# Three chunks of 768 tokens instead of four of 576, with the up operands in a ring of four places

**Profiler page.** The page is one execution under the profiler, slowest core; times in us unless marked ns, Lnnn a source line. Parts: engine busy times, 40 slices in busy tenths (PEclk is TensorE's granted clock), DMA queues, the critical chain, the costliest instruction groups (busy, mean ns, idle before and its releaser), DMA issues.

```text
span 1994.3 us, 40293 instructions
## 1 busy us (share of the span) xinstructions
PE 1935.8 (97%) x15096; PEld 1900.3 (95%) x15096; DVE 1592.8 (80%) x2347; ACT 894.3 (45%) x1683; POOL 644.3 (32%) x515
## 2 busy tenths in 40 slices
PE   8888999999889999999999999999999999999998
PEld 6678999999889999999999999999999999999998
DVE  6967887787877889888788878887788878887885
ACT  7765655564555443333324333333334333433334
POOL 5733333233223235323333233323323232323300
PEclk9899999999999999999999999999999999999999
DMA  9965666666886576666676666657666666766553
GB/s 236 304 216 186 216 205 205 203 228 213 289 287 200 190 253 209 220 218 228 190 236 221 206 211 222 230 189 238 206 224 208 222 211 207 234 202 231 184 185 96
DMA packets 123071, 431.64 MB, mean 216 GB/s; under 512 B 12928, under 2 KB 12928, under 8 KB 122880
## 3 DMA queue, kind: packets, MB, share of 16 engines
q1 hardware_dynamic: 122880, 429.07, 66.0%
HBM read 391.20 MB, written 37.82 MB: 215 GB/s over the span
## 4 chain that ended last, share of the span: by engine, by line
PE 82%; DVE 8%; issue 4%; ACT 3%; DMA 2%; POOL 1%; ACTq 0%; DVEq 0%; SPq 0%; POOLq 0%
PE ps L1224 26%; PE ps L1226 26%; PE ps L1228 26%; DMA scratch<-k_dram 1%; DVE hb L939 1%; PE ps L1186 1%; DVE ss L911 1%; DVE yacc L1007 1%; DVE hb L980 1%; DMA x_store<-pbx 1%; ACT ss L732 1%; PE ps L1212 1%; PE ps L1202 1%; ACT etmp L744 1%; DVE hb L918 1%
## 5 line engine op out<-in xcount | busy, mean ns | idle before, releaser
L1224 PE MATMUL ps<-ss,w2t 128*128 128x288 f32 x2240 | 664.5, 297 | 16.8 <-DVE yacc L1007 15.3
L1224 PE MATMUL ps<-xs,w1t 128*128 128x288 f32 x2240 | 662.9, 296 | 12.9 <-DVE hb L980 7.5
L1226 PE MATMUL ps<-ss,w2t 128*128 128x288 f32 x2240 | 667.7, 298 | 0.0
L1228 PE MATMUL ps<-ss,w2t 128*128 128x288 f32 x2240 | 665.4, 297 | 0.0
L732 ACT ACTIVATE ss<-hb 128x576 fp32r<-128x576 f32 x560 | 372.1, 682 | 649.5 <-DVE hb L987 309.4
L1226 PE MATMUL ps<-xs,w1t 128*128 128x288 f32 x2240 | 662.6, 296 | 0.0
L1228 PE MATMUL ps<-xs,w1t 128*128 128x288 f32 x2240 | 662.0, 296 | 0.0
L1007 DVE TENSOR_TENSOR yacc<-ps,yacc 128x576 f32<-128x576 f32 x528 | 398.1, 754 | 158.6 <-PE ps L1228 156.8
L911 DVE TENSOR_TENSOR ss<-hb,ss 128x576 fp32r<-128x576 f32 x560 | 421.0, 756 | 30.8 <-ACT ss L732 12.8
L1224 PEld LDWEIGHTS ps<-ss,w2t 128*128 128x128 f32 x2240 | 424.4, 189 | 20.8 <-DVE ss L911 17.6
L1224 PEld LDWEIGHTS ps<-xs,w1t 128*128 128x128 f32 x2240 | 423.4, 189 | 15.2 <-issue 15.1
(11 more groups left out here) (95 smaller groups left out, 1394.9 us busy)
## 6 DMA issues: line engine op xcount, KB each, us to landing
xs<-x_store SPq DMA_DIRECT2D x545, 576.0 KB, 3.8
wraw<-moe_w_dram SPq DMA_DIRECT2D x32, 1024.0 KB, 6.9
x_store<-pbx SPq DMA_DIRECT2D x31, 576.0 KB, 3.6
x_store<-xs SPq DMA_DIRECT2D x15, 576.0 KB, 3.7
pbx<-p_store SPq DMA_DIRECT2D x28, 288.0 KB, 4.2
x_store<-w2t SPq DMA_DIRECT2D x10, 576.0 KB, 4.7
scratch<-q_dram SPq DMA_DIRECT2D x16, 288.0 KB, 6.3
scratch<-k_dram SPq DMA_DIRECT2D x16, 288.0 KB, 7.9
```

The costliest lines, as they stand in the source:

```text
L1224: nc.tensor.matmul(bank, w_parts[:, step, 0, cols], hi, start=step in FRESH and kt == 0, stop=False, skip_group_check=True)
L1226: nc.tensor.matmul(bank, w_parts[:, step, 0, cols], lo, start=False, stop=False, skip_group_check=True)
L1228: last = nc.tensor.matmul(bank, w_parts[:, step, 1, cols], hi, start=False, stop=kt == 1, skip_group_check=True)
```

**Old kernel.**

- median of three runs: 1996.07 us
- profiled execution, its time: 1996.23 us
- its span, first to last instruction: 1994.3 us
- PE matmul, PE weight load busy: 1935.8 us (97%), 1900.3 us (95%)
- DVE, ACT, POOL busy: 1592.8 (80%), 894.3 (45%), 644.3 us (32%)
- mean granted clock of TensorE: 0.993
- DMA: 431.64 MB, mean 216 GB/s

**Computes.**

```python
scores = np.where(mask, scale * (q @ k.T), -1e9)      # mask: 0 <= i - j < 64
attn = exp(scores - max) / (sum + 1e-09); x = attn @ v
h = x @ w_in
x = np.where(h > 0.0, h, np.exp(np.minimum(h, 0.0)) - 1.0) @ w_out
logits = x @ w_gate
P = np.exp(logits - logits.max())
for _ in range(8):
    P /= P.sum(1, keepdims=True) + 1e-09
    P /= P.sum(0, keepdims=True) + 1e-09
    P *= N / E
for e in range(E):
    out += P[:, e:e + 1] * (np.maximum(x @ w1[e], 0.0) @ w2[e])
```

**Change tried.** There are three chunks of 768 tokens: 60 rounds, 12 of them in the dense layer, and matmuls of 384 columns in the dense products. All operations on quarters grow from 576 to 768 columns. `xs` shrinks to four places, used in turn: the operand of running step q = 7r + k lies in place q mod 4, and its load is issued when product q - 4 is done. Chunk 2 of the attention output is split in windows 1 and 2, and all three chunks of the dense layer's output in windows 11 to 15, each piece directly into the place where the up product reads it. Places in `w2t` (four) are used for chunk 1 and for steps 4 to 6 of chunk 0. `etmp` and a place for one sum lie in `pb`, and small attention tensors in the scratch space. POOL makes x sums during attention only. The gate moves: the maximum is taken two steps earlier, Sinkhorn steps come at every second step of windows 14 (step 6) to 16 (step 4), and P is stored in window 17 at step 1; `scale_y` stands in windows 17 to 19, and the loads of P for expert 1 are issued behind it. The weight work of a group is spread over three windows. The diff, cut:

```diff
-    CHUNKS = B
-    CT = S
+    CHUNKS = 3
+    CT = B * S // CHUNKS
...
+    RING = 4
...
+    GATE_WINDOW = FF_ROUNDS - CHUNKS + 2
+    for w, cc in [(1, 2)] + [(GATE_WINDOW + c, CHUNKS + c) for c in range(CHUNKS)]:
+        for at, step in ((3, 0), (4, 1), (5, 2), (6, 3)):
+            XPREP[w][at].append((cc, step))
+        for at, step in ((0, 4), (2, 5), (3, 6)):
+            XPREP[w + 1][at].append((cc, step))
+        XSUMS[w][4] = [(cc, 0), (cc, 1)]
+        XSUMS[w][5] = [(cc, 2), (cc, 3)]
+    for w in range(1, FF_ROUNDS + CHUNKS):
+
+        XPREP[w][3].sort()
+    POOL_SUMS = (0, 1)
+    DVE_SUMS = (2,) + tuple(range(CHUNKS, 2 * CHUNKS))
+    XORDER = [(cc, step) for cc in POOL_SUMS for step in IN_PLACE]
...
+    FIRST = tuple(range(CHUNKS)) + tuple(range(FF_ROUNDS, FF_ROUNDS + CHUNKS))
+
+    STAGED = [piece for piece in XORDER if piece[0] == 1 or piece[0] == 0 and piece[1] >= RING]
+    STAGES = 4
...
+    SINK_HOPS = [(MAX_WINDOW + (i + 3) // 4, 2 * ((i + 3) % 4)) for i in range(SINKHORN_STEPS)]
+    P_HOP = (SCALE_WINDOW - 2, 6)
...
-        xs = sb("xs", [P, STEPS, 2, QN], F32R)
+        xs = sb("xs", [P, RING, 2, QN], F32R)
...
+        def x_home(cc, k):
+            if (cc, k) in STAGED:
+                return stage[:, STAGED.index((cc, k)) % STAGES]
+            return xs[:, (STEPS * FIRST[cc] + k) % RING]
...
+        def wait_place(engine, q):
+
+            if q >= RING:
+                engine.wait_ge(c_done, q - RING + 1)
+                if is_direct(q - RING):
+                    wait_x_stored(engine, chunk_of(q - RING), (q - RING) % STEPS)
...
+        for cc in POOL_SUMS:
+            first = units_of(cc) + VALUE_LAG + 1
+            for at, step in zip((0, 1, 3, 5, 6, 8, 9), IN_PLACE):
+                ATT_X[first + at] = (cc, step)
+            for n, at in enumerate((2, 2, 3, 5)):
+                ATT_X_SUMS[first + at, n] = cc
...
+        COPIED = tuple(range(CHUNKS - 1)) + tuple(range(FF_ROUNDS, FF_ROUNDS + CHUNKS))
...
+            def load_xs(q):
+                if q >= ROUNDS * STEPS or is_direct(q):
                     return
-                c = r % CHUNKS
-                sp.wait_ge(c_done, STEPS * (r - 1) + step + 1)
-                if r <= CHUNKS and is_direct(r - 1, step):
-
-                    wait_x_stored(sp, r - 1, STEP_PIECE[step])
-                wait_x_stored(sp, c + (CHUNKS if r >= FF_ROUNDS else 0), STEP_PIECE[step])
-                sp.dma_start(xs[:, step].rearrange("p h n -> p (h n)").bitcast(F32),
-                             x_store[c + (CHUNKS if r >= FF_ROUNDS else 0), step]).then_inc(xs_loaded[step], 16)
-
-            def load_p(tile, e, c, done):
+                wait_place(sp, q)
+                cc, k = chunk_of(q), q % STEPS
+                wait_x_stored(sp, cc, k)
+                sp.dma_start(xs[:, q % RING].rearrange("p h n -> p (h n)").bitcast(F32), x_store[cc, k]) \
+                    .then_inc(xs_loaded[q % RING], 16)
...
+                    load_xs(STEPS * w + step + RING)
+
+                    for piece in XPREP[w][step - 1] if step > 0 else XPREP[w - 1][STEPS - 1] if w > 0 else ():
+                        store_x(*piece)
                     if step == 4 and c == 0 and g + 1 < GROUPS:
                         load_raw(g + 1, 0)
                     if step == 5 and c == 1 and g + 1 < GROUPS:
                         load_raw(g + 1, 1)
-                if w == SCALE_WINDOW - 1:
-                    for i in range(2):
-                        sp.wait_ge(p_placed, 1)
-                        sp.dma_start(p_store[i * TT:(i + 1) * TT, :], p_turned[:, i, :]).then_inc(p_stored, 16)
-                    sp.wait_ge(p_stored, 32)
-                    for c1 in range(CHUNKS):
-                        load_p(pb[:, c1, :], 1, c1, pb_loaded[c1])
-                        if c1 < 2:
-                            load_p(etmp[:, c1, :], 0, c1, p0_loaded[c1])
-                if SCALE_WINDOW <= w < SCALE_WINDOW + 2:
-                    c1 = w - SCALE_WINDOW
-                    sp.wait_ge(y_scaled, c1 + 1)
-                    load_p(etmp[:, c1, :], 0, c1 + 2, p0_loaded[c1])
-                e, half = divmod(g - FF_GROUPS, HALVES)
+                    if w == SCALE_WINDOW - 1 and step == 1:
+                        for i in range(2):
+                            sp.wait_ge(p_placed, 1)
+                            sp.dma_start(p_store[i * TT:(i + 1) * TT, :], p_turned[:, i, :]).then_inc(p_stored, 16)
+                        sp.wait_ge(p_stored, 32)
+                        for c1 in range(CHUNKS):
+                            load_p(0, c1)
+                    if SCALE_WINDOW - 1 <= w < SCALE_WINDOW - 1 + CHUNKS and step == 5:
+                        c1 = w - (SCALE_WINDOW - 1)
+                        sp.wait_ge(y_scaled, c1 + 1)
+                        load_p(1, c1)
...
                 if not last and c == 2:
+                    weight_lo(g + 1, 0, 1)
+                    weight_lo(g + 1, 0, 2)
                     weight_sum_t2(g + 1, 1)
...
                 else:
+                    wait_place(act, STEPS * FIRST[cc] + k)
+                if k == 2 and cc in DVE_SUMS:
+                    nc.scalar.activation(x_home(cc, k)[:, 0, :], s2_place, ACT.Copy).then_inc(x_hi_done, 1)
...
-                if w == MAX_WINDOW - 1 and at == 6:
+                if w == MAX_WINDOW - 1 and at == 4:
                     dve.wait_ge(logits_placed, CHUNKS)
...
+                if SCALE_WINDOW - 1 <= w < SCALE_WINDOW - 1 + CHUNKS:
+                    scale_y(w - (SCALE_WINDOW - 1))
...
+                q = STEPS * r + step
+                if is_direct(q):
+                    pe.wait_ge(x_lo_done, XINDEX[chunk_of(q), step] + 1)
                 else:
-                    pe.wait_ge(xs_loaded[step], 16 * (r + 1 - directs(r, step)))
+                    pe.wait_ge(xs_loaded[q % RING], 16 * (q // RING + 1 - directs(q)))
```

More of the change, by code:

```diff
@@ L23 @@
 FRESH = (0, 1, 3)
[L24 to L25 removed]
+IN_PLACE = (0, 5, 1, 2, 3, 4, 6)
 def build_program(nc, q, k, v, w_in, w_out, w_gate, w1, w2, out):
@@ L624, in _ @@
                     weight_sum_t2(g + 1, 0)
+                    weight_sum_t4(g + 1, 0)
                 if not last and c == 2:
+                    weight_lo(g + 1, 0, 3)
+                    weight_lo(g + 1, 0, 4)
                     weight_sum_t4(g + 1, 1)
-                if not last and c == 3:
-                    weight_lo(g + 1, 0, 4)
-                if w == GATE_WINDOW:
-                    for i in range(4):
-                        x_sum(CHUNKS, i)
         @block.scalar
@@ L1213, in attention, with product @@
                     last.then_inc(prob_turned, 1)
-            def product(banks, step, w_parts, x_parts, done, between=None):
+            def product(banks, step, w_parts, place, x_parts, done, between=None):
                 for j in range(2):
@@ L1348, in _ @@
                     else:
-                        for t in range(3 * step, min(3 * step + 3, 3 * CHUNK_TILES)):
+                        for t in range(3 * step, min(3 * step + 3, (CHUNKS - 1) * CHUNK_TILES)):
                             turn_out(t)
```

285 lines of the change are left out of this document (115 added, 170 removed).

**Forecast.** PE was taken as the bound, 89% of the span being the price of one matmul. 1994.3 - 50.9 - 1.8 - 23.7 + 1 + 1.4 - 8.3 + 4.1 = 1916.1 us of span, forecast 1917 us, range 1888 to 1962.

**After the run.** Faster: a run takes 1.2% less time than it did.

The changed kernel takes 1971.74 us (median of 4, 1971.64 to 1972.59), the kernel before, run beside it, 1994.66. The ratio is 0.9884, 95% interval 0.9867 to 0.9901: faster by 1.2%, where 1917 us were forecast. 55 us of the forecast gain did not come. The profiled execution took 1971.78 us, 1.8 over its span of 1970.0.

What follows compares the result with a forecast made beforehand.

Steps and rivals of the forecast that it cites:

- The matmul, 173.2 ns: Dense products: a 384-column matmul takes 160.0 + 13.2 ns, a full window 29.10 us; 50.9 us less over full windows.
- Fixed cost per matmul: Dense products: the 13.2 ns over the column time stay the same at any width, taken as owned by the weight load.
- the rate: Rival for dense products: a limit on feeding columns makes a matmul 177.6 ns, total 1958 us; chance 0.11.
- the floor: Rival for dense products: the weight load sets a 133.2 ns minimum, 384 columns take 160.0 ns, total 1806 us; chance 0.11.
- Windows 11 to 17, 20 us of excess: Splitting x for the experts and Sinkhorn: store waits go, excess over full-window time falls from 43.7 to 20 us, 23.7 less.
- rival 3: Windows 11 to 17: excess keeps its share because late DVE work makes PE wait for PSUM; +37 us, 1954 us; chance 0.12.
- Windows 1 to 3: Start after attention, now two windows of pieces and sums: excess falls from 16.3 to 8 us, 8.3 less (range 3 to 14).
- Windows 4 to 10: Early windows, formerly 4 to 13: chain delay shrinks, excess 1 us in all instead of 2.8, 1.8 less.
- window 0: First window, up products alone: some seven chain links grow by 0.2 us each; +1.4 us (0 to +4).
- tail: End of the kernel: longer down products and 8 tiles instead of 6 in the last chunk; +4.1 us (2 to 6).
- the ring at no cost: Four x places instead of seven: loads start seven products, 14.5 us, before use, and still land in time; cost nothing.
- Rival 4: x loads: SP waits and 1 MB weight loads delay them, PE stops 38 times; 2012 us at 2.5 us each; chance 0.06.

Runs made afterwards that it cites:

- the sweep: A kernel of its own with matmuls alone, 96 at each width from 128 to 512 columns, not a change to either kernel: 173.32 ns a matmul at 384 columns.

**Why the prediction was wrong.**

It had the sign and the main term's kind right, and summed to 1916.1 us of span; 1970.0 were measured. Two steps failed: the size of the matmul term, and the excess of windows 11 to 17, taken as stall alone. The 53.9 between, by its steps:

- **The matmul, 173.2 ns: +20.5.** Fixed cost per matmul was the right choice of the three, by the sweep (13.33 ns; the rate and the floor are out). Its reason, that the weight load owns the fixed part, was not tested, so the choice was in part luck. The size failed on a term I had not thought of: 59 x (29.447 - 29.10). Padding ss gives 29.12. From the trace before, with 132.6 and 133.8 ns hidden in one mean of 133.19, nothing pointed to it, but a spacing known only at 288 columns deserved a range of some 2 ns more on either side; the bound of 175 that I had set for "wrong" was just passed.
- **Windows 11 to 17, 20 us of excess: +25.8.** This is the step that failed in its reasoning, in three ways.
  - I took all 43.7 us of excess before as stall that better staging removes. 17.6 of it were small matmuls. Before, they covered waits of PE and so cost little (3 us for three quarters of them); with the waits gone they would stand bare. The row was in front of me: the earlier trace rows give 24 of them 2.16 us, and eight such blocks are 17 us of PE's own work, which staging does not remove. I used that row only for the floor. Quartering the gate took 13 us off after.
  - Half clock was not priced: 11.9 us after against 5.4 before. A stretch of 3.4 us makes 10 or 11 matmuls 320 ns long in place of 175, about 1.5 us. Some follow an idle time and some a gate block, which grew from 24 to 32 matmuls; before, none of the eight blocks was followed by half clock. With the blocks spread none was after either.
  - Sinkhorn was put at a hop every second step. It is so inside a window only, and a DVE hop of 3.2 us plus DVE's other work does not fit one step of 4.2. Two steps apart everywhere, these windows were 4.6 us shorter in the trace (3.6 in the median, within the noise).
  
  What I got right here: the store wait is gone from the chain, and PE's 3.9 us wait for the maximum shrank to 1.7. But idle time fell only from 20.8 to 15.5. DVE's work in window 12, 31.2 us by my count, was measured at 35.9, in a window that itself took 44.1. The amount was right all the same: windows 11 to 13 hold 89.0 us of it (25.70 + 35.88 + 27.44) where 90.1 were forecast, and 115.8 us of time. DVE has room on the whole and is late in places; delaying its sums made it worse, and moving them to POOL gained nothing. That is rival 3 by its symptom (+37 over the forecast against +25.8), though not by its price: PE waited for DVE only 14 us in all.
- **Windows 1 to 3: +5.5.** 13.5 us of excess against 8, where I took part of 16.3 as gone. Split as above it is 9.5 us idle and 4.0 at half clock, after 12.0 and 4.3 before: half clock stayed, and 8.0 of the idle time are two waits for a snapshot sum of DVE (L979). No experiment was made on it. (The granted clock of 0.93 in the working is 0.94 in the earlier trace rows.)
- **Windows 4 to 10: -1**, no excess at all. **Attention -0.4, window 0 +1.5** (23.0 us here with two stretches at half clock, from 114.6 and 124.9; 21.5 in four other runs, which had only the second; 21.1 to 21.2 in six with none, padded and not), **tail +2.0** (36.0 against 34; not examined). 
- **Ordinary DVE operations, the dense stage without gaps, the ring at no cost: right.** 0.95 us, but 1.28 for the remainder of an x piece (1.15 forecast) and 3.83 for `scale_y` (3.35); PE busy in every microsecond of windows 18 to 59; a load a step later costs nothing. DVE has 973.83 / 42 = 23.2 us a window for 23.4 forecast. Rival 4 is out.
